# Second channel product turned round: weights stationary, channels on partitions, the last 64 channels as high and low halves

## What was changed

`channel_out` takes the weights as the stationary operand and streams the hidden slice of 384 positions, so that its three banks hold channels x positions. Channels 0 to 127 and 128 to 255 take three matmuls each. For the last 64 channels the stationary tile is 64 columns of high and 64 columns of low weights side by side, and two matmuls (with `h_hi`, with `h_lo`) put the high weights' part on partitions 0 to 63 and the low weights' part on 64 to 127 of one bank; VectorE adds both halves, once straight and once crosswise, to `x2`. `h2`, its copies and the transposes are gone, the sums go from PSUM to `x2` directly, and the cuts into `x2_hi` and `x2_lo` go by channel tile instead of by position tile. `ch2_hi` and `ch2_lo` are laid out anew.

```diff
--- before
+++ after
@@ -62,7 +62,9 @@
 ATT_STEPS = NC + 1
 ATT_AT = {0: 0, 2: 1, 4: 2, 6: 3, 8: 4, 10: 5, 11: 6}
 
-TURN_AT = {2: (0, 1), 3: (2,)}
+ORDER = (2, 0, 1)
+HIGH_AT = {1: (2, 0), 2: (1,)}
+LOW_AT = {2: (2, 0), 3: (1,)}
 CONV_AT = {3: (0, 0), 4: (0, 1), 5: (1, 0), 6: (1, 1), 7: (2, 0), 8: (2, 1)}
 SIG_AT = {5: 0, 7: 1, 9: 2}
 VAL_AT = {8: 0, 9: 1, 10: 2}
@@ -96,22 +98,17 @@
         jobs += attention(0, n)
     for q in range(NQ):
         if q % 2 == 0:
-            if q > 0:
-                jobs += [("x2", q - 1, t) for t in range(TT)]
             jobs += [("u", q + k, d) for k in range(2) for d in range(3)]
         for i in range(STEPS):
             if i < FT:
                 jobs.append(("ch1", q, i))
             if q == 0 and i in ATT_AT:
                 jobs += attention(1, ATT_AT[i])
-            if q % 2 == 1 and i in TURN_AT:
-                jobs += [("x2", q - 1, t) for t in TURN_AT[i]]
             if q > 0 and i in VAL_AT:
                 jobs.append(("val", q - 1, VAL_AT[i]))
             if 0 < q < NQ - 1 and i in OUT_AT:
                 jobs += [("out", q - 1, t) for t in OUT_AT[i]]
-    return jobs + ([("out", NQ - 2, 0)] + [("x2", NQ - 1, t) for t in range(TT)]
-                   + [("out", NQ - 2, t) for t in range(1, TT)] + [("conv", NQ - 1)])
+    return jobs + [("out", NQ - 2, t) for t in range(TT)] + [("conv", NQ - 1)]
 
 
 def build(nc, qT, kT, kn, vn, on, fg, ig, gates, tok1, tok2, ch1, ch2, val, wout, conv, ident, masks, out):
@@ -141,8 +138,8 @@
         ch1_hi = sb("ch1_hi", [P, 2, F_CH], F32R)
         ch1_lo = sb("ch1_lo", [P, 2, F_CH], F32R)
         ch1_st = sb("ch1_st", [P, F_CH], F32R)
-        ch2_hi = sb("ch2_hi", [P, FT, DM], F32R)
-        ch2_lo = sb("ch2_lo", [P, FT, DM], F32R)
+        ch2_hi = sb("ch2_hi", [P, FT, DX], F32R)
+        ch2_lo = sb("ch2_lo", [P, FT, 2 * P], F32R)
         val_at = spot[0]
         val_hi = sb("val_hi", [P, 2, DX], F32R)
         val_lo = sb("val_lo", [P, 2, DX], F32R)
@@ -161,8 +158,7 @@
         gates_at = spot[0]
         u_hi = [sb(f"u_hi{k}", [P, 3, T], F32R) for k in range(2)]
         u_lo = [sb(f"u_lo{k}", [P, 3, T], F32R) for k in range(2)]
-        h2 = sb("h2", [P, TT, DX])
-        ht = sb("ht", [64 + D1, HG * L], at=gates_at + 4 * 4 * 3 * T)
+        ht = sb("ht", [64 + D1, HG * L])
         place = [gates_at]
 
         def early(name, shape):
@@ -239,12 +235,12 @@
             return ctx.enter_context(nc.psum_tensor(name, [P, 512], F32))
 
         shared = [bank("shared0"), bank("shared1")]
-        h2_ps = [bank(f"h2_ps{t}") for t in range(TT)]
+        h2_ps = [bank(f"h2_ps{d}") for d in range(3)]
         s_ps = [bank("s_ps0"), bank("s_ps1")]
         hv_ps = bank("hv_ps")
         tok_ps = [h2_ps[0:ET], s_ps]
 
-        mask_ps = h2_ps[MASK_BANK][:, DM:DM + L]
+        mask_ps = h2_ps[MASK_BANK][:, DX:DX + L]
         spread_ps = h2_ps[0:2]
 
         last_ps = {("val", NQ - 1, d): ps for d, ps in enumerate(s_ps + [hv_ps])}
...
@@ -547,6 +543,14 @@
             eng.wait_ge(split_hi, p + 1)
             pairs, stacked = hi_lo_of(p)
             alone = not (pairs and stacked)
+            if PIECES[p][0] == "ch2":
+                f = 4 * PIECES[p][1] + 2 * which
+                (raw, hi, lo), = pairs
+                raw, hi, lo = [t[:, 2 * which:2 * which + 2, :] for t in (raw, hi, lo)]
+                eng.tensor_tensor(lo, raw[:, :, 0:2 * P], hi[:, :, 0:2 * P].bitcast(F32), ALU.subtract)
+                eng.tensor_tensor(ch2_hi[:, f:f + 2, DM:DX], raw[:, :, 2 * P:DM], hi[:, :, 2 * P:DM].bitcast(F32),
+                                  ALU.subtract).then_inc(split[p], 1)
+                return
             if alone and stacked and which in (0, 1):
                 raw, st = stacked
                 half = slice(which * raw.shape[1] // 2, (which + 1) * raw.shape[1] // 2)
@@ -660,10 +664,10 @@
 
             q = NQ - 1
             full(pool, ("val", q - 1, 2))
-            for t in range(TT):
-                pool.wait_ge(x2_hi_ready, TT * q + t + 1)
-                pool.tensor_tensor(x2_lo[:, :, tile_cols(t)], x2[:, :, KW - 1 + t * P:KW - 1 + (t + 1) * P],
-                                   x2_hi[:, :, tile_cols(t)].bitcast(F32), ALU.subtract).then_inc(x2_lo_ready, 1)
+            for at, d in enumerate(ORDER):
+                pool.wait_ge(x2_hi_ready, 3 * q + at + 1)
+                pool.tensor_tensor(x2_lo[:, d, :], x2[:, d, KW - 1:KW - 1 + T], x2_hi[:, d, :].bitcast(F32),
+                                   ALU.subtract).then_inc(x2_lo_ready, 1)
 
         @block.scalar
         def _(act):
@@ -714,21 +718,13 @@
                 if (b, n) in LOAD_AT:
                     piece(act, LOAD_AT[b, n])
 
-            def take_h2(q, t):
-                act.wait_ge(h2_full, TT * q + t + 1)
-                if q > 0:
-                    full(act, ("x2", q - 1, t))
-                act.activation(h2[:, t, 0:DM], h2_ps[t][:, 0:DM], ACT.Copy)
-                act.activation(h2[:, t, DM:DX], h2_ps[t][:, 2 * P:DM], ACT.Copy).then_inc(h2_out[t], 1)
-
-            def x2_high(q, t):
-                done(act, ("x2", q, t))
+            def x2_high(q, d):
+                act.wait_ge(x2_ready[d], q + 1)
                 if q == 0:
                     y_waits(act, NU - 1)
                 else:
                     full(act, ("val", q - 1, 2))
-                act.activation(x2_hi[:, :, tile_cols(t)], x2[:, :, KW - 1 + t * P:KW - 1 + (t + 1) * P],
-                               ACT.Copy).then_inc(x2_hi_ready, 1)
+                act.activation(x2_hi[:, d, :], x2[:, d, KW - 1:KW - 1 + T], ACT.Copy).then_inc(x2_hi_ready, 1)
 
             def sigmoid(q, d):
                 act.wait_ge(conv_done, 3 * q + d + 1)
@@ -786,8 +782,8 @@
             for q in range(NQ):
                 if q % 2 == 0:
                     if q > 0:
-                        for t in range(TT):
-                            x2_high(q - 1, t)
+                        for d in ORDER:
+                            x2_high(q - 1, d)
                         hidden_a(q // 2)
                     for d in range(3):
                         key = ("u", q, d)
@@ -824,9 +820,9 @@
                         act.activation(h_hi[i % 3][:], ps_of(key)[:, 0:T], ACT.Relu).then_inc(hi_ready, 1)
                     if q == 0 and i in ATT_AT:
                         attention(1, ATT_AT[i])
-                    if q % 2 == 1 and i in TURN_AT:
-                        for t in TURN_AT[i]:
-                            x2_high(q - 1, t)
+                    if q % 2 == 1 and i in HIGH_AT:
+                        for d in HIGH_AT[i]:
+                            x2_high(q - 1, d)
                     if q > 0 and i in SIG_AT:
                         sigmoid(q - 1, SIG_AT[i])
                     if q > 0 and i in VAL_AT:
@@ -834,14 +830,12 @@
                     if 0 < q < NQ - 1 and i in OUT_AT:
                         for t in OUT_AT[i]:
                             output(q - 1, t)
-                take_h2(q, 0)
-                take_h2(q, 2)
                 if q == 0:
                     make_diag()
             q = NQ - 1
             output(q - 1, 0)
-            for t in range(TT):
-                x2_high(q, t)
+            for d in ORDER:
+                x2_high(q, d)
 
             act.wait_ge(gv_lo_ready, 3 * q)
             for d in range(2):
@@ -1001,24 +995,26 @@
                 if n + 1 < NC:
                     exponents(u + 1)
 
-            def take_h2(q, t):
-                dve.wait_ge(h2_full, TT * q + t + 1)
-                if q > 0:
-                    full(dve, ("x2", q - 1, t))
-                dve.tensor_copy(h2[:, t, 0:DM], h2_ps[t][:, 0:DM])
-                dve.tensor_copy(h2[:, t, DM:DX], h2_ps[t][:, 2 * P:DM]).then_inc(h2_out[t], 1)
-
-            def x2_tile(q, t):
-                key = ("x2", q, t)
-                full(dve, key)
-                dve.wait_ge(x2_base, 3 * (q + 1))
-                xt = x2[:, :, KW - 1 + t * P:KW - 1 + (t + 1) * P]
-                took(dve.tensor_tensor(xt, ps_of(key)[:, 0:T].rearrange("p (d l) -> p d l", l=P), xt, ALU.add), key)
-
-            def x2_low(q, t):
-                dve.wait_ge(x2_hi_ready, TT * q + t + 1)
-                dve.tensor_tensor(x2_lo[:, :, tile_cols(t)], x2[:, :, KW - 1 + t * P:KW - 1 + (t + 1) * P],
-                                  x2_hi[:, :, tile_cols(t)].bitcast(F32), ALU.subtract).then_inc(x2_lo_ready, 1)
+            def x2_add(q, d):
+
+                dve.wait_ge(h2_full, 3 * q + ORDER.index(d) + 1)
+                dve.wait_ge(x2_base, 3 * q + d + 1)
+                xt = x2[:, d, KW - 1:KW - 1 + T]
+                return dve.tensor_tensor(xt, h2_ps[d][:, 0:T], xt, ALU.add)
+
+            def x2_halves(q, step):
+
+                dve.wait_ge(vector_step, step)
+                for r, other, done_sem in ((slice(0, 64), slice(64, P), half_added),
+                                           (slice(64, P), slice(0, 64), x2_ready[2])):
```

(93 more changed lines are left out.)

## The program it belongs to

```python
# attention over 2 batches, 8 heads, 768 positions, 40 per head; x is its output, 2 x 768 x 320
# w_tok1 768x256, w_tok2 256x768, w_ch1 320x1536, w_ch2 1536x320
xt = x.transpose(0, 2, 1)
h = np.maximum(xt @ w_tok1, 0.0) @ w_tok2
u = x + h.transpose(0, 2, 1)
h2 = np.maximum(u @ w_ch1, 0.0) @ w_ch2
x = u + h2
# gate
xp = np.concatenate([zeros((B, K - 1, D)), x], axis=1)      # K = 5
gate_pre = sum(conv_w[k] * xp[:, k:k + S, :] for k in range(K))
out = (1 / (1 + np.exp(-gate_pre))) * (x @ w_val) @ w_out
```

## Where the time went without the edit

| | |
|---|---|
| time, median of 3 runs | 280.9 us (279.95 to 281.16) |
| time of the profiled execution | 280.42 us |
| span of its instructions | 278.6 us |
| TensorE matmul / weight load busy | 261.3 us (94%) / 243.4 us (87%) |
| VectorE busy | 164.7 us (59%) |
| ScalarE busy | 114.3 us (41%) |
| GpSimd busy | 78.3 us (28%) |
| chain that ended last, TensorE's share | 82% |
| TensorE clock granted | full speed in all 40 slices |

### One profiled run, no edit

One profiled execution on the slowest core, in us unless ns is written; L12 is line 12 of the kernel. 1 busy time (PEld: TensorE's weight loads), 2 busy tenths in 40 slices (PEclk: granted clock), 3 DMA queues, 4 the chain that ended last, 5 costly groups with the idle time before them and its releaser, 6 DMA issues.

```text
span 278.6 us, 5247 instructions
## 1 busy us (share of the span) xinstructions
PE 261.3 (94%) x1996; PEld 243.4 (87%) x1996; DVE 164.7 (59%) x391; ACT 114.3 (41%) x213; POOL 78.3 (28%) x97
## 2 busy tenths in 40 slices
PE   2978799999999999999999999999999999999995
PEld 1977688677899999999999987999999999999884
DVE  5488777586858656646874204637653168653572
ACT  2653655497645253363423224321222332232631
POOL 3135588713857333471004000000040000040400
PEclk9999999999999999999999999999999999999999
DMA  7699987975874402200000010000000100000012
GB/s 225 168 273 319 309 252 203 299 250 173 187 225 117 125 2 87 70 3 1 0 2 0 24 51 0 0 2 0 0 2 9 61 2 1 0 2 0 25 49 71
DMA packets 25849, 25.01 MB, mean 90 GB/s; under 512 B 13920, under 2 KB 21824, under 8 KB 25824
## 3 DMA queue, kind: packets, MB, share of 16 engines
q1 hardware_dynamic: 21408, 17.97, 23.2%
q10 hardware_dynamic: 4416, 6.70, 7.3%
HBM read 22.65 MB, written 2.02 MB: 89 GB/s over the span
## 4 chain that ended last, share of the span: by engine, by line
PE 82%; issue 5%; ACT 5%; DVE 3%; POOL 3%; DMA 1%; ACTq 0%; POOLq 0%; DVEq 0%
PE shared L1164 31%; PE h_ps L1317 23%; PE hv_ps L1183 3%; PE hv_ps L1187 3%; PE h_ps L1251 2%; PE s_ps L1251 2%; PE s_ps L1206 2%; PE s_ps L1216 2%; PE shared L1278 2%; PE shared L1238 1%; POOL qs L611 1%; PE shared L1331 1%; PE h_ps L1379 1%; PE shared L1457 1%; PE shared L1228 1%
## 5 line engine op out<-in xcount | busy, mean ns | idle before, releaser
L1097 DVE SCALAR_TENSOR_TENSOR h_lo<-shared,h_hi 128x384 fp32r<-128x384 f32 x48 | 26.6, 557 | 39.3 <-ACT h_hi L824 39.1
L1317 PE MATMUL h_ps<-ch_hi,h_hi 128*128 128x320 f32 x144 | 45.4, 315 | 0.0
L824 ACT ACTIVATE h_hi<-shared 128x384 fp32r<-128x384 f32 x48 | 23.3, 488 | 52.5 <-PE shared L1164 49.4
L1317 PE MATMUL h_ps<-ch_hi,h_lo 128*128 128x320 f32 x144 | 44.5, 309 | 0.0
L1317 PE MATMUL h_ps<-ch_lo,h_hi 128*128 128x320 f32 x144 | 44.3, 308 | 0.0
L1164 PE MATMUL shared<-u_hi,ch_hi 128*128 128x384 f32 x96 | 33.0, 344 | 1.1 <-DVE h_lo L1097 0.6
L1164 PE MATMUL shared<-u_lo,ch_hi 128*128 128x384 f32 x96 | 32.5, 338 | 0.0
L1164 PE MATMUL shared<-u_hi,ch_lo 128*128 128x384 f32 x96 | 32.4, 338 | 0.0
L1032 DVE SCALAR_TENSOR_TENSOR gate<-x,conv_sb,gate 128x384 f32<-128x384 f32 x44 | 27.6, 635 | 2.2 <-ACT gate L848 1.2
L1317 PEld LDWEIGHTS h_ps<-ch_hi,h_hi 128*128 128x128 f32 x144 | 27.1, 188 | 0.4 <-issue 0.2
L1317 PEld LDWEIGHTS h_ps<-ch_lo,h_hi 128*128 128x128 f32 x144 | 27.1, 188 | 0.0
(11 more groups left out here) (190 smaller groups left out, 550.8 us busy)
## 6 DMA issues: line engine op xcount, KB each, us to landing
G_all<-G_scratch SPq DMA_DIRECT2D x11, 512.0 KB, 5.2
o_sig<-on ACTq DMA_DIRECT2D x2, 960.0 KB, 6.3
k_in<-kT SPq DMA_DIRECT2D x24, 80.0 KB
q_in<-qT SPq DMA_DIRECT2D x24, 80.0 KB
v_in<-vn SPq DMA_DIRECT2D x12, 160.0 KB, 6.1
stage<-ch ACTq DMA_DIRECT2D x3, 640.0 KB, 5.8
out<-o_sb SPq DMA_DIRECT2D x12, 160.0 KB, 1.9
kn_in<-kn SPq DMA_DIRECT2D x10, 160.0 KB, 5.9
```

Source lines behind the costliest of these rows:

```text
L824: act.activation(h_hi[i % 3][:], ps_of(key)[:, 0:T], ACT.Relu).then_inc(hi_ready, 1)
L1097: took(dve.scalar_tensor_tensor(out=h_lo[i % 3][:], in0=ps_of(key)[:, 0:T], scalar=0.0, in1=h_hi[i % 3][:].bitcast(F32), op0=ALU.max, op1= ...
L1317: last = pe.matmul(h2_ps[t][:, 0:DM], a[:, tile_cols(t)], w[:, f, :], start=(f == 0 and n == 0), stop=(f == FT - 1 and n == 2))
```

## Measured

Change in run time: +1.8%.

| | before | changed |
|---|---|---|
| median | 281.03 us (279.95 to 281.26, 4 runs) | 286.31 us (284.68 to 286.78, 4 runs) |
| time of the profiled execution | 280.42 us | 284.68 us |
| its span | 278.6 us | 282.8 us |

The ratio is 1.0185, with a 95% interval of 1.0135 to 1.0235: slower by 5.3 us, where 1.25 us faster was forecast. The profiled execution of the changed kernel is the fastest of its four, so its trace accounts for 4.2 us of growth and not for all 5.3.

What follows compares the result with a forecast made beforehand. From quarter 1 TensorE's own instructions were taken to bound the kernel, other engines mattering only at seams. Sum: +4.1 - 4.0 - 0.45 - 0.9 = -1.25 us, so 280.9 becomes 279.6 us, range 278.3 to 281.2 us.

Steps and rivals of the forecast that it cites:

- The step that failed: Between quarters 0 and 1: without ScalarE's copies to h2, some 0.45 us of TensorE's waits go.
- The slow side: Quarter ends: four VectorE adds delay h_lo, 0.7 us at three seams, wide matmuls cost 0.10 us; 282.4 us; slower chance 0.11.
- The product's own cost: Second product: eight matmuls of 384 columns for nine of 320 add 0.08 to 0.10 us in 48 slices; 4.1 us taken.
- 4.0 us of turns saved: Second product's output: 12 groups of three transposes at 0.33 us each are removed, together 4.0 us.
- The forecast's 1.39 us: Second product: a slice of eight 384-column matmuls where nothing disturbs, read from the first product; nine old ones cost 1.31 us.
- upper bound of 1.41 us: Second product: a slice of eight 384-column matmuls, as the first product shows them, 0.10 us above the old 1.31 us.
- The tail: Last projections to convolution, 4.32 us: turns of 1.0 us go, also 0.9 us waiting for shared banks and VectorE's adds.

## Afterwards

### Why the prediction was wrong

**The main cause.** Turning the product round made VectorE need the base of `x2` (u_hi + u_lo, to which the product is added) at the end of quarter 0, near 121.7 us, when GpSimd has it only at 125.74 us. VectorE works in order, waited 4.53 us there, and cut the next hidden slice 4 us late; TensorE stood for 4.02 us and then ran its next 16 matmuls 0.32 us apart in place of 0.173. That is 6.1 us of a span that grew by 4.2. With the base moved ahead in GpSimd's queue and `x2` in a place of its own, products, adds and all else as in the change, the kernel took 278.78 us (0.9943 of the kernel before, 0.9921 to 0.9966), 7.5 us less than the change as made (6.8 by the ratios). The same wait put into the kernel before, with nothing else, made that one 284.34 us.

**The step that failed.** The forecast took the seam between quarters 0 and 1 for a gain: 0.45 us of waits would go with ScalarE's copies to `h2`. It asked what the change takes off the engines there and not what its new instructions wait for. VectorE's new add has two inputs: the PSUM bank, early, and the base, late. The trace of the kernel before had the second: GpSimd's sum from 123.24 to 126.18 us, well behind the end of quarter 0 at 121.7, with VectorE's old adds at 127.43, after it. The 0.45 us did go: with an early base the 24 matmuls over the seam take 4.21 us, as forecast.

**The clock.** No term stood for it. In the stretch from 128.6 to 134.0 us the changed kernel shows a granted clock of 0.50, that is 1.2 GHz, and matmuls of 384 columns exactly 0.32 us apart; TensorE had done nothing for the 4.02 us before. The Trainium skill, page "TensorE: Matmul & The Clock Gate", section "Wait — 56ns, not 53.3ns?", gives the start-to-start of matmuls in the low state as the columns over 1.2 GHz, an estimate of 320 ns for 384 columns; by that rule, the trace agrees. With 22 matmuls whose results nobody reads put into the gap the clock stayed at full speed, though the gap's end stayed where it was, and the 16 matmuls took 2.4 us less (283.62 us in all).

**The slow side.** The strongest way against the forecast was that four VectorE adds in a row, over 2 us, would hold up the cut, 282.4 us in all. They take 2.2 us and hold up nothing: with an early base VectorE is done 0.31 us before the slice comes, and that kernel's trace has no wait of TensorE from 125 to 230 us, where the two later seams lie. The place was right, the reason not, and the price, 0.7 us a seam at three seams, was far too small for the one seam that broke.

**The product's own cost, right in kind.** Forecast: +0.08 to 0.10 us a slice, 4.1 us in all, against 4.0 us of turns saved. Measured: 1.387 against 1.313 us, 0.074 a slice, 2.7 us for the 36 slices of quarters 1 to 3. For the 12 slices of quarter 0 no price can be told: quarter 1 starts 0.2 us later than before in the changed kernel and 0.95 us later with the early base. The turns put back as bare work cost 0.33 us a group again. The forecast's 1.39 us, from one slice of the old trace, was the right price; its upper bound of 1.41 us was no price of width: it came from where the operands lie, since the kernel before itself drops to 1.39 us when one buffer is moved (279.73 us, 0.9972 of it).

**The tail, half right.** Forecast: turns of 1.0 us and waits of 0.9 us both go. The turns went. The waits were replaced: the convolution needs the shared bank that ScalarE empties only after three cuts into `x2_hi` and the first taps of the gate's convolution for two channel tiles, so TensorE stood for 1.04 us. With the taps on VectorE the gap went and, with the early base, the kernel took 277.31 us (0.9877, 0.9853 to 0.9902).

**Balance.** Without the late base the forecast would have held, in part by luck: it was 0.9954 of the kernel before (279.6 of 280.9 us), and with the early base 0.9943 was measured (0.9921 to 0.9966). The turns and the wide products were priced nearly right; the 0.9 us of the tail did not go, and the placement, in no term, gave back about as much. The one dependency that was not looked up weighed more than the whole forecast sum of -1.25 us.

### What to carry to other kernels

When a change hands an engine a new instruction, look up when each of its inputs is ready in the old trace, not only the one that the change is about, and what stands behind it in that engine's queue: an engine that works in order passes a late input on to everything after it. Price a new idle stretch of TensorE with the clock it may lose (2.4 us here on top of 4.0), and treat a base or a copy whose time "costs nothing" as free only while its reader stays where it is. Taking out an intermediate that only existed for layout paid little here, about 0.3% within overlapping intervals, and only once the new waits were cleared.

### What the runs showed of the hardware

- The length of TensorE's idle stretch at this seam and what followed, one profile each: 1.95 us, pace kept; 2.65 us, eight matmuls 0.32 us apart; 4.02 us and 4.10 us, sixteen. In the 10 executions of the kernel with the shortest of these, times spread from 280.32 to 283.91 us. The length of one stretch does not decide alone: near 20 us, in the first batch's attention, stretches of 2.03 us (changed kernel) and 2.00 us (with the 22 matmuls added) were followed by a granted clock of 0.50, and stretches of 2.12 us (early base) and 2.29 us (old product, `x2` moved) by 1.00.
- At full clock a stream of fp32r matmuls with a weight load each moves 384 columns in 0.173 us and 320 in 0.146. The section of the Trainium skill named above gives columns over 2.4 GHz plus 2.5 ns, estimates of 162.5 and 135.8 ns; here it is 10 to 11 ns more in both widths, so the difference a slice (0.074 us measured, an estimate of 0.078 by that section) comes out nearly the same.
- Moving one buffer and what follows it by 4,656 bytes took a slice of eight matmuls from 1.41 to 1.39 us, and the kernel down by 0.28% (0.9955 to 0.999). Which address matters was not tried.
- The float32 convolution in the tail took 3.24 us before and 3.49 us in all kernels with the turned product, whether TensorE had waited ahead of it or not. Why is open.
